# Narrower expert groups with wider tails, moved weight pieces, per-tile lane comparisons and eight unread products

### What does this kernel compute?

```python
def _moe_ref(x, expert_emb, tau, w1, w2):            # x is (3072, 384): the attention's output
    xn = x / (np.linalg.norm(x, axis=-1, keepdims=True) + 1e-06)
    en = expert_emb / (np.linalg.norm(expert_emb, axis=-1, keepdims=True) + 1e-06)
    logits = xn @ en.T / tau
    expert_idx = np.argmax(logits, axis=1)
    ...                                              # softmax; gate_w is the chosen expert's share
    for e in range(8):
        mask = expert_idx == e
        h = np.maximum(x[mask] @ w1[e], 0.0)         # w1[e] is 384 x 1024
        out[mask] = gate_w[mask, None] * (h @ w2[e]) # w2[e] is 1024 x 384
    return out

def _moe2_ref(x, w_in, w_out):                       # w_in is 384 x 2048, w_out 2048 x 384
    h = x @ w_in
    g = np.where(h > 0.0, h, np.exp(np.minimum(h, 0.0)) - 1.0)
    return g @ w_out
```

### What was edited?

The group shrinks from 352 to 320 columns and a tail grows from 64 to 128, with the count of tails to match. The weight pieces are taken in another order: pieces 8 and 7 of the dense layer's weights beside the first two hidden products of a group, the sums of piece 8 after the fifth, and the next expert's pieces after that. The lane masks are made by 24 operations of one tile each, with a scalar for each partition, from float16 lanes. The counting of tails moves from before the gates to between the second and third low parts of the sorted tiles, and TensorE reads the counts after its first three transposes. Eight products of 512 columns that nobody reads stand on TensorE around those transposes. In the dense layer the seven products stand in another order, TensorE signals three times in a block, and each half of a block's rows is scattered as soon as it is complete.

```diff
-GROUP = 352
-TAIL = 64
+GROUP = 320
+TAIL = 128
...
     def turn(self, e, j):
 
         if j < 7:
-            return j if e == 0 else NPC * e + j - 2
-        return NPC * e + j + 7 if e < E_N - 1 else NPC * e + j
+            return j if e == 0 else NPC * e + j
+        return NPC * e + (8 if j == 7 else 7)
...
     def load(self, sp, e, j, before):
 
         if before is not None:
             self.ready(sp, *before)
+            if before[1] == 8:
+                sp.wait_ge(self.s_sum, 4 * before[0] + 4)
...
-    lanes = sb("lanes", [P, P])
+    lanes = sb("lanes", [P, P], F16)
...
-        for part in range(3):
-            ts = slice(THIRD * part, THIRD * part + THIRD)
-            nc.vector.tensor_tensor(in_lane[:, ts, :], lanes[:].unsqueeze(1).to_broadcast([P, THIRD, P]),
-                                    over(pos_lo[:, ts], P), ALU.is_equal).then_inc(s_il, 1)
-            if part == 0:
+        for t in range(NT):
+            last = nc.vector.tensor_scalar(in_lane[:, t, :], lanes[:], pos_lo[:, t:t + 1], None, ALU.is_equal)
+            if t % THIRD == THIRD - 1:
+                last.then_inc(s_il, 1)
+            if t == THIRD - 1:
...
+        dve.wait_ge(s_pp, 3)
+        nc.vector.tensor_scalar(gate[:], gate_bank[:, 0:NT], 1 / GATE_SC, None, ALU.mult).then_inc(s_gate, 1)
+
+    def count_tails(dve):
         link(nc.vector.tensor_tensor(cnt[:], firsts[:, 1:E_N + 1], firsts[:, 0:E_N], ALU.subtract))
         link(nc.vector.tensor_scalar(cnt[:], cnt[:], float(GROUP), 0.0, ALU.subtract, ALU.max))
         link(nc.vector.tensor_scalar(cnt_i[:, 0], cnt[:], float(TAIL - 1), None, ALU.add))
-        link(nc.vector.tensor_scalar(cnt_i[:, 1], cnt_i[:, 0], 6, None, ALU.logical_shift_right))
+        link(nc.vector.tensor_scalar(cnt_i[:, 1], cnt_i[:, 0], 7, None, ALU.logical_shift_right))
         link(nc.vector.tensor_scalar(tiles[:, :, 0], cnt_i[:, 1], 1.0, None, ALU.max))
         nc.vector.tensor_copy(tiles[:, :, 1], firsts[:, 0:E_N]).then_inc(s_tiles, 1)
-        dve.wait_ge(s_pp, 3)
-        nc.vector.tensor_scalar(gate[:], gate_bank[:, 0:NT], 1 / GATE_SC, None, ALU.mult).then_inc(s_gate, 1)
...
+    busy = weights.we1[:, 0, 0, 0, :]
...
     def pieces_with(e, m):
 
-        if m < FC - 1:
-            return [(e + 1, m)] if e + 1 < E_N else []
-        return [(e, 7), (e, 8)]
+        if m < 2:
+            return [(e, 8 - m)]
+        if e == E_N - 1:
+            return []
+        return [(e + 1, m - 2)] if m < FC - 1 else [(e + 1, 5), (e + 1, 6)]
...
-        for t in range(FIRST_TILES):
-            turn_tile(t)
+        def keep_busy(n):
+            for i in range(n):
+                nc.tensor.matmul(y_bank[1 + i % 2][:, :], busy[:, 0:P], busy[:, P:P + 512], start=True, stop=True)
+
+        keep_busy(4)
+        turn_tile(0)
+        turn_tile(1)
+        keep_busy(1)
+        turn_tile(2)
+        keep_busy(3)
+        at = shares(pe)
         pe.wait_ge(s_tl, FIRST_TILES)
...
                 for pair in pieces_with(e, m):
                     weights.high(act, *pair)
-            weights.sums_high(act, e)
+                if m == 4:
+                    weights.sums_high(act, e)
...
         gate_tile(2)
         low_tile(1)
+        count_tails(dve)
         low_tile(2)
...
                 for pair in pieces_with(e, m):
                     weights.low(dve, *pair)
-            weights.sums_low(dve, e)
+                if m == 4:
+                    weights.sums_low(dve, e)
...
-    PRODUCTS = [(A11, B11, 0, 0), (A12, B21, 0, 1), (A22, T4, 1, 0),
-                (S3, T3, 2, 1), (S1, T1, 1, 1), (S2, T2, 2, 0), (S4, B22, 3, 0)]
-    FREE_AFTER = {0: 2, 1: 6, 2: 3, 3: 7}
-    STARTS = {0: 0, 1: 2, 2: 3, 3: 6}
-    STOPS = {0: 1, 1: 4, 2: 5, 3: 6}
+    PRODUCTS = [(A11, B11, 0, 0), (A12, B21, 0, 1), (S1, T1, 1, 0), (S2, T2, 1, 1),
+                (S4, B22, 2, 0), (S3, T3, 3, 0), (A22, T4, 3, 1)]
+    FREE_AFTER = {0: 2, 1: 3, 2: 4, 3: 7}
+    STARTS = {0: 0, 1: 2, 2: 4, 3: 5}
+    STOPS = {0: 1, 1: 3, 2: 4, 3: 6}
...
-            if p == PAIRS - 1:
-                last.then_inc(s_op, 1)
+                if p == PAIRS - 1 and i in (1, 4, 6):
+                    last.then_inc(s_op, 1)
...
             for s in range(2):
+                pool.wait_ge(s_oc, 7 * done - 3 + 3 * s)
```

More of the change, by code:

```diff
@@ L923, in ready, with all_ready @@
             eng.wait_ge(self.s_lo, q + 1 if q < 2 else q - 2)
-        if j == 8:
-            eng.wait_ge(self.s_sl, e + 1)
+    def all_ready(self, eng):
+        self.ready(eng, E_N - 1, 7)
+        eng.wait_ge(self.s_sl, E_N)
     def load(self, sp, e, j, before):
@@ L1219, in scalar, with link @@
         nc.scalar.activation(in_tile_lo[:], in_tile[:], ACT.Copy, scale=id_lo[:, 0:1]).then_inc(s_ids[1], 1)
-    def vector(dve):
[L1222 to L1228, removed]
+    count = [0]
+    def link(ins):
+        count[0] += 1
+        ins.then_inc(s_c, 1)
+        nc.vector.wait_ge(s_c, count[0])
+    def vector(dve):
         def over(ap, n):
@@ L1317, in vector, with experts @@
         link(nc.vector.tensor_scalar(cnt_i[:, 0], cnt[:], float(TAIL - 1), None, ALU.add))
-        link(nc.vector.tensor_scalar(cnt_i[:, 1], cnt_i[:, 0], 6, None, ALU.logical_shift_right))
+        link(nc.vector.tensor_scalar(cnt_i[:, 1], cnt_i[:, 0], 7, None, ALU.logical_shift_right))
         link(nc.vector.tensor_scalar(tiles[:, :, 0], cnt_i[:, 1], 1.0, None, ALU.max))
         nc.vector.tensor_copy(tiles[:, :, 1], firsts[:, 0:E_N]).then_inc(s_tiles, 1)
-        dve.wait_ge(s_pp, 3)
-        nc.vector.tensor_scalar(gate[:], gate_bank[:, 0:NT], 1 / GATE_SC, None, ALU.mult).then_inc(s_gate, 1)
-    return sync, gpsimd, tensor, scalar, vector
-def experts(nc, ctx, sems, pers, weights, x_rows):
+    return sync, gpsimd, tensor, scalar, vector, count_tails
+def experts(nc, ctx, sems, pers, weights, x_rows, count_tails):
     xrows, ident, tiles, gate, s_row, bank = (pers[n] for n in ("xrows", "ident", "tiles", "gate", "s_row", "bank"))
@@ L1418, in tensor @@
     def tensor(pe):
-        at = shares(pe)
         def turn_tile(t):
@@ L1692, in output @@
             for i, (left, right, to, half) in enumerate(PRODUCTS):
-                if i in (0, 3):
+                if i in (0, 2):
                     pe.wait_ge(s_gl, 2 * k + (1 if i == 0 else 2))
@@ L1702, in output @@
                                             stop=p == PAIRS - 1 and a == 1 and i == STOPS[to], skip_group_check=True)
-            if p == PAIRS - 1:
-                last.then_inc(s_op, 1)
+                if p == PAIRS - 1 and i in (1, 4, 6):
+                    last.then_inc(s_op, 1)
         pe.wait_ge(pers["s_tyl"], pe.snap(pers["done"][pe], min_val=1, max_val=E_N * TAILS) + 1)
-        weights.ready(pe, E_N - 1, 8)
+        weights.all_ready(pe)
         for p in range(LAG):
@@ L1743, in take_first @@
         def take_first(done):
-            act.wait_ge(s_op, done)
+            act.wait_ge(s_op, 3 * done - 2)
             need(act, s_oc, 7 * done - 7)
@@ L1788, in combine @@
             dve.wait_ge(s_of, done)
+            dve.wait_ge(s_op, 3 * done - 1)
             need(dve, s_out, (done - 1) * 32)
             u = [upper[:, i] for i in range(3)]
-            step(1, u[0], 2, 0, first[:], 0)
+            step(1, u[0], 1, 1, first[:], 0)
             step(2, o_rows[:, 0, 0:HD], 0, 1, first[:], 0)
[L1793 to L1797, removed]
+            step(3, u[1], 1, 0, u[0], 1)
+            step(4, o_rows[:, 0, HD:DM], 2, 0, u[1], 3)
+            dve.wait_ge(s_op, 3 * done)
+            step(5, u[2], 3, 0, u[0], 0)
+            step(6, o_rows[:, 1, HD:DM], 3, 0, u[1], 0)
+            step(7, o_rows[:, 1, 0:HD], 3, 1, u[2], 5)
         def body(blk):
@@ L1814, in send_block @@
             nc.gpsimd.tensor_copy(dest[:], perm[:, bass.ds(done * 2 - 2, 2)]).then_inc(s_place, 1)
-            pool.wait_ge(s_place, 2 * done - 1)
-            pool.wait_ge(s_oc, 7 * done)
-            pool.sem_inc(s_place, 1)
+            pool.wait_ge(s_place, 3 * done - 2)
             for s in range(2):
+                pool.wait_ge(s_oc, 7 * done - 3 + 3 * s)
+                pool.sem_inc(s_place, 1)
                 nc.gpsimd.indirect_dma_start(
@@ L1875, in build @@
             with ExitStack() as part:
-                r_sync, r_gpsimd, r_tensor, r_scalar, r_vector = route(nc, part, ctx, pers, weights, x_rows)
+                r_sync, r_gpsimd, r_tensor, r_scalar, r_vector, r_count = route(nc, part, ctx, pers, weights, x_rows)
             with ExitStack() as part:
-                e_sync, e_gpsimd, e_tensor, e_scalar, e_vector = experts(nc, part, ctx, pers, weights, x_rows)
+                e_sync, e_gpsimd, e_tensor, e_scalar, e_vector = experts(nc, part, ctx, pers, weights, x_rows, r_count)
         d_gpsimd, d_tensor, d_scalar, d_vector = dense(nc, ctx, ctx, pers, weights, out)
```

### What did one profiled run look like?

How to read it: one execution, slowest core, us unless ns; L and a number is a source line. 1 busy time by engine, 2 the same in 40 slices (tenths; PEclk the granted TensorE clock), 3 DMA queues, 4 the chain that set the end, 5 groups by cost and what they waited for, 6 DMA issues and landing times. The chain is left out here.

```text
span 963.9 us, 32828 instructions
## 1 busy us (share of the span) xinstructions
PE 867.0 (90%) x13353; PEld 743.5 (77%) x13353; DVE 693.7 (72%) x1457; ACT 627.8 (65%) x1265; POOL 291.9 (30%) x364
## 2 busy tenths in 40 slices
PE   2898999999987578999899999999999999999995
PEld 2787887888876356666666677999999999999995
DVE  7776787887765779556546623988788887788884
ACT  3676777787775557656555634876767676666772
POOL 6576777676642275101111110011001111011110
PEclk9999999999997879999999999999999999999998
DMA  9143454434313266444445400000000000000000
GB/s 323 28 137 114 143 153 143 120 115 133 93 28 99 72 209 185 140 134 146 121 130 164 132 2 1 2 18 18 1 16 16 16 16 13 3 16 16 16 17 17
DMA packets 38687, 78.80 MB, mean 82 GB/s; under 512 B 4392, under 2 KB 27056, under 8 KB 38576
## 3 DMA queue, kind: packets, MB, share of 16 engines
q1 hardware_dynamic: 35504, 67.76, 23.5%
q0 software_dynamic: 3072, 9.44, 2.8%
HBM read 67.74 MB, written 9.44 MB: 80 GB/s over the span
## 5 line engine op out<-in xcount | busy, mean ns | idle before, releaser
L1685 PE MATMUL bank<-x_or_y,wd 128*128 (+1 forms) x1728 | 203.4, 273 | 1.3 <-DVE x_or_y L1612 1.3
L1685 PEld LDWEIGHTS bank<-x_or_y,wd 128*128 128x128 f16 x1728 | 167.6, 98 | 19.0 <-DVE x_or_y L1612 1.4
L1700 PE MATMUL bank<-rows_or_wd,gd_hi 128*128 128x192 f16 x1344 | 173.9, 246 | 0.0
L1700 PE MATMUL bank<-rows_or_wd,gd_lo 128*128 128x192 f16 x672 | 165.3, 246 | 0.0
L1820 POOL DMA_INDIRECT out<-o_rows,dest x24 | 28.7, 1197 | 349.0 <-POOLq L1818 345.3
L1700 PEld LDWEIGHTS bank<-rows_or_wd,gd_hi 128*128 128x128 f16 x1344 | 121.8, 98 | 2.8
L1730 ACT ACTIVATE hd_neg<-bank 128x512 f32<-128x512 f32 x96 | 57.3, 597 | 95.6 <-PE bank L1685 95.5
L694 DVE CAST_PREDICATED merge<-pair_mask,bankA 128x512 f16<-128x512 uint16 x120 | 85.0, 708 | 37.3 <-PE bankA L397 36.7
L1445 PE MATMUL bank<-x_or_y,we 128*128 x576 | 97.6, 320 | 1.4 <-DVE x_or_y L1566 1.4
L1766 DVE SCALAR_TENSOR_TENSOR gd<-hd_exp,hd 128x512 f32<-128x512 f32 x96 | 66.3, 691 | 44.4 <-ACT hd_exp L1734 42.4
L1458 PE MATMUL bank<-h_hi,we 128*128 128x352 f16 x384 | 93.9, 312 | 0.0
(11 more groups left out here) (236 smaller groups left out, 1990.8 us busy)
## 6 DMA issues: line engine op xcount, KB each, us to landing
kq_t<-in_kq_rows SPq DMA_DIRECT2D x24, 512.0 KB, 3.8
stage<-in_moe_w SPq DMA_DIRECT2D x24, 512.0 KB, 3.7
stage<-in_moe_w SPq DMA_DIRECT2D x32, 384.0 KB, 3.8
k_tok<-in_k_pad SPq DMA_DIRECT2D x24, 384.0 KB, 4.4
k_norm<-in_k_tok SPq DMA_DIRECT2D x24, 192.0 KB, 4.5
v_in<-in_v_tok SPq DMA_DIRECT2D x24, 192.0 KB, 4.4
x_rows<-rows_or_wd SPq DMA_DIRECT2D x48, 96.0 KB, 3.9
stage<-in_moe_w_in SPq DMA_DIRECT2D x8, 384.0 KB, 3.6
```

Of the source, the lines that this page charges most:

```text
L1685: last = nc.tensor.matmul(h_bank[p % 4][:, NB * j:NB * j + NB], wd1[:, a, c, P * f:P * f + P], y_t[:, b, c, bass.ds(blk * NB, NB)], start= ...
L1700: last = nc.tensor.matmul(o_bank[to][:, HD * half:HD * half + HD], (g_lo if a else g_hi)[:, p, left, :], wd2[:, p, b, right, :], start=p = ...
```

### What were the times without the change?

| what | us |
|---|---|
| median of 3 runs | 960.13 (959.42 to 960.69) |
| the profiled execution | 965.66 |
| its span | 963.9 |
| TensorE (PE) busy in the span | 867.0 (90%) |
| VectorE (DVE) busy | 693.7 (72%) |
| ScalarE (ACT) busy | 627.8 (65%) |
| GpSimd (POOL) busy | 291.9 (30%) |

### What was expected?

TensorE was taken to bound the expert stage; groups -15.5 us, waits -9, front -2, tails plus 13, 21 or 29 gave 946.5, 954.5 or 962.5 us. It predicted 950 us, 942 to 959.

### Did it help?

The edit hardly moved the run time (+0.41%).

The change made the kernel slower by 0.4%: 965.10 us (961.94 to 968.33, 12 runs) against 960.09 us (955.68 to 964.70, 12 runs), a ratio of 1.0041 with a 95% interval of 1.0022 to 1.0061. The profiled execution after has a span of 966.0 us against 963.9.

A forecast was written before the change was run, and what follows sets the result against it.

The forecast's parts named there:

- the one on the waits: Expert stage, group ends: weight sums move to mid-group, so TensorE's 15.0 us wait for t_lo falls to 6, saving 9.
- Groups and tails: Expert stage: 320-column groups save about 15.5 us; 128-column tails at 7.8 us each give back 13, 21 or 29.
- 8, 9 or 10 tails: Expert stage: tails left of ten after widening, costing 62, 70 or 78 us; first two counts held about equally likely.
- The front: Ahead of and at the first expert products: 1 us off the lane comparisons and 1 from unread products, together 2.
- its sum: Whole kernel: -15.5 - 9 - 2 plus 13, 21 or 29 us; the smallest give-back leads to 946.5 us.

### Why was the prediction wrong?

The forecast was 950 us, a gain of about 1%; the kernel got 0.4% slower (965.1 against 960.1 us, ratio 1.0041, 1.0022 to 1.0061). The step that failed is the one on the waits. In the kernel before, TensorE waited 15.0 us over ten tails for t_lo, the low part of a tail's hidden values, which the vector engine made late because work on the dense layer's weights stood at the end of each group. The forecast said: "That work moves to the middle of the group; I expect the 15.0 us to fall to 6, saving 9". It looked at what the move takes away from the end of a group, and put at nothing what the move puts the work behind: a new wait of 14.75 us in expert 0.

**The main cause.** The new order loads piece 8 of the dense layer's weights first in a group, and the load that reuses its buffer, that of expert 1's second weight piece, waits until GpSimd has made the sums of piece 8. In expert 0 GpSimd comes to those sums only after all 24 gathers of the sorted rows, which take it from 338.9 to 371.8 us, and a memset. The sums ended at 376.4 us, the weight piece landed at 380.06, and the scalar engine had stood 14.75 us for it, with the vector engine and TensorE behind it. Before, the sums of expert 0 were made at the end of its group (377.9 to 381.2 us), when the gathers were over, and the load behind them belonged to a later group. The cause is shown by one edit to the changed kernel, the sums of expert 0 made before the gathers, in time in which GpSimd is idle: it took 953.3 us, 11.8 less than the changed kernel, ratio to the kernel before 0.9919 (0.9895 to 0.9943), the wait was gone, and from the permutation (the row order that the gathers wait for) to the last tail's output copy the trace has 246.6 us in place of 261.0. The DMA engines, which might have been thought too busy, moved more in the same stretch, 179 GB/s against 158. The reverse agrees: the new order put alone into the kernel before brought the same wait, 15.28 us, and took 960.85 us (ratio 0.9997), where the forecast has the move gain 9 us.

The stop also cost clock. TensorE had no product from 370 to 381 us, and its granted clock was 0.50 from 381 to 385 us (the lower of its two levels, 1.2 GHz) and 0.63 from 385 to 390; with the sums made early it kept 1.00 from 365 to 390 us. This is part of the 14.4 us between 246.6 and 261.0.

GpSimd's order decides here. The Trainium skill, page "Perfetto Trace Analysis", section "Tensor Engine Instruction (MATMUL, LD_WEIGHTS)", says of the other engines that "ACT/DVE/GPSIMD are strict FIFO". The traces agree: GpSimd took the sums up at 327.1 us, as their data landed, when it was asked for them early, and at 374.05 us when they stood behind the gathers.

**The waits at the tails.** Here the mechanism was right and the size too small: 15.0 us of waiting for t_lo fell to 3.3 us with the new order alone, and to none in the changed kernel, where 6 were expected to stay. Past the first expert the move gains: an expert of one tail takes 26.15 us with the new order and the old widths, against 28.5 and 28.7 in the trace of the kernel before.

**Groups and tails.** Of 8, 9 or 10 tails the forecast held eight or nine likely, and eight it was. A product of 320 columns was scaled from 0.150 us at 352 to 0.136, which saves about 15.5 us in the groups; the distances seen agree (27.8 us an expert, less 144 tail products of 0.057, leaves 19.6, which is 144 of 0.136). A tail was mis-sized: 0.054 us a product was scaled and 0.057 measured, 8.2 us a tail and not 7.8, so eight take 65 us and not 62. Against 49 us before that gives back 16 of the 15.5, where the forecast had 13. So the widths bring nothing. This is seen directly with the sums made early: from the permutation to the last tail's output copy it took 246.6 us with the new widths and 246.8 with the old. Six experts took 27.8 us each with the new widths and 26.15 with the old; an expert with a second tail took 27.8 against 31.46, the last expert's tails ended 1.8 us sooner with the new widths, and expert 0 came to its output copies 4.7 us sooner. The medians, 953.3 us with the new widths and 949.7 with the old, lean to the old ones, but their intervals overlap (0.9895 to 0.9943 and 0.9819 to 0.9905), and 3.3 of the 3.6 us between the two traced spans lie ahead of the permutation, so the lean is not shown to be due to the widths.

**The front.** The forecast took 2 us off ahead of the expert products: 1 for the lane comparisons and 1 for unread products that keep TensorE busy. The lane comparisons got longer and not shorter, by 0.5 us: from the start of the instruction that makes their operand to the permutation 5.64 us against 5.14. Sixteen comparisons of 128 elements took 2.69 us, 0.168 us each; two of 1024 elements had taken 2.36, 1.18 us each, for as much work as eight small ones, which take 1.34. The Trainium skill, page "VectorE: DVE Perf Modes", section "The TRN2 errata — SBUF-src ops pay a fixed extra latency per instruction", says that one large tile pays that latency once and many small tiles pay it once per tile. The times go the same way, but the operation and the number types changed too, so no run here shows that latency by itself. The unread products did what was hoped, 1.39 us for the first nine expert products against 2.82; without them, in the kernel with the early sums, the nine took 2.58 us at half the granted clock (0.50 against 1.00). But the counts of tails are now made later, 9.3 us after the permutation against 4.0, and TensorE reads them just before the first nine products, which start 1.7 us behind the counts with the unread products and without them. They start 11.0 us after the permutation against 10.2; the kernel before with the new order of pieces alone, where the counting keeps its old place, has 10.1. That the counts hold them is argued from these times, as no run moved the counting alone. Net, the second nine start 12.9 us after the permutation against 13.8.

**What was left out.** At the end, from the last product to the end of the span, it took 10.0 us against 11.3. The earlier scatter of half a block is the likely reason; no run had the new order of the dense layer alone. The forecast counted it as nothing.

**What stays open.** From the permutation to the last tail's copy the traces have 261.0 us after and 260.2 before; with lanes and end added, the parts touched by the change come out even, and the 2.1 us between the spans already lie ahead of the lane comparisons, in code that did not change. The medians differ by 5 us. The profiled execution of the kernel before took 965.66 us, 5.6 above its median, so one execution of each does not resolve this rest, and no stage is named for it. The same holds for the forecast, which took its waits from that execution and its base of 960 us from the median. With eight tails its sum was -13.5 us; with the wait in expert 0 taken away, the spans of the traces differ by -12.5 us (951.4 against 963.9), but the medians by -6.5. That the traces come so near to the sum is in part luck, because the waits gave more than forecast and the widths and the front less.

### What carries over to other kernels?

When work moves to an earlier place, follow every buffer and semaphore that it holds, and on each engine read what stands ahead of its new helper in that engine's own order; the first round of a loop, where start-up work still fills a queue, is where it went wrong here. A kernel may gain in seven rounds and lose it all in the first, so read the length of each round and not the mean. When a remainder loop runs at least once, widening it by 64 columns to narrow the main part by 32 costs on every round and pays only where it saves a round: here 1.65 us more for an expert of one tail, 3.7 us less for one that would have needed a second.

### What did the runs show that was not expected?

The 24 indirect gathers of 128 rows hold GpSimd's order for 32.8 us (338.93 to 371.75): most start 1.25 us after the one before, the mean is 1.39, and nothing else on GpSimd starts among them. That is long enough to hide or to block any other work given to that engine. And executions differ in the stage ahead of the change: the instruction ahead of the lane comparisons, behind an attention stage that is the same in all, started between 329.3 and 332.8 us in the six traces.
